# Column softmax weights turned in blocks by VectorE and moved between partitions by 16 transfers, in place of TensorE transposes

**Trace summary.** One profiled execution on the slowest core, in us unless ns is written; L12 is line 12 of the kernel. 1 busy time (PEld: TensorE's weight loads), 2 busy tenths in 40 slices (PEclk: granted clock), 3 DMA queues, 4 the chain that ended last, 5 costly groups with the idle time before them and its releaser, 6 DMA issues.

```text
span 1115.9 us, 18680 instructions
## 1 busy us (share of the span) xinstructions
PE 1091.7 (98%) x6754; PEld 885.3 (79%) x6755; DVE 640.9 (57%) x1431; ACT 406.4 (36%) x856; POOL 201.3 (18%) x298
## 2 busy tenths in 40 slices
PE   6999999999999999999999999999999999999997
PEld 3777777777777777777777889889998989888896
DVE  7685574765855855856755577654333336376242
ACT  4344343443443443534433555241121124244121
POOL 1100011020020020020200303523232232333331
PEclk9999999999999999999999999999999999999999
DMA  9499296495792991920131201557121123644110
GB/s 338 138 286 254 82 296 197 143 303 129 207 295 74 271 296 53 288 90 1 39 76 45 88 1 49 130 159 197 38 57 39 55 57 70 184 94 139 40 51 27
DMA packets 75123, 150.03 MB, mean 134 GB/s; under 512 B 13343, under 2 KB 14623, under 8 KB 75040
## 3 DMA queue, kind: packets, MB, share of 16 engines
q1 hardware_dynamic: 61808, 115.47, 37.0%
q0 software_dynamic: 13248, 33.71, 10.1%
HBM read 131.24 MB, written 92.01 MB: 200 GB/s over the span
## 4 chain that ended last, share of the span: by engine, by line
PE 78%; DVE 11%; DMA 4%; ACT 3%; issue 2%; POOL 1%; DVEq 0%; SPq 0%; POOLq 0%; ACTq 0%
PE bank L524 25%; PE bank L526 24%; PE bank L525 24%; PE bank L557 2%; DMA rows_dram<-y_buf,row_i 2%; DVE g_buf L1201 2%; DMA raw<-w_dram 1%; DVE gT_lo L1211 1%; PE bank L575 1%; ACT gT_hi L949 1%; PE bank L602 1%; DVE w_lo L1377 1%; ACT g_buf L941 1%; ACT sent_by_tile L919 1%; PE bank L535 1%
## 5 line engine op out<-in xcount | busy, mean ns | idle before, releaser
L524 PE MATMUL bank<-wout_lo,gT_hi 128*128 128x512 f32 x544 | 214.2, 394 | 0.0
L526 PE MATMUL bank<-wout_hi,gT_hi 128*128 128x512 f32 x544 | 212.4, 390 | 0.0
L525 PE MATMUL bank<-wout_hi,gT_lo 128*128 128x512 f32 x544 | 212.1, 390 | 0.0
L1201 DVE TENSOR_TENSOR g_buf<-g_buf,bank 128x512 f32<-128x512 f32 (+1 forms) x144 | 94.0, 653 | 98.9 <-ACT g_buf L941 98.8
L524 PE MATMUL bank<-xgT_lo,w_hi 128*128 128x256 f32 x512 | 144.8, 283 | 1.8 <-DVE hT_lo L1520 0.9
L526 PE MATMUL bank<-xgT_hi,w_hi 128*128 128x256 f32 x512 | 144.1, 281 | 0.0
L525 PE MATMUL bank<-xgT_hi,w_lo 128*128 128x256 f32 x512 | 144.0, 281 | 0.0
L949 ACT CAST gT_hi<-g_buf 128x512 fp32r<-128x512 f32 (+1 forms) x144 | 86.0, 597 | 155.3 <-DVE g_buf L1201 155.2
L417 POOL DMA_INDIRECT rows_dram<-y_buf,row_i x34 | 34.8, 1024 | 544.5 <-DVE row_i L1324 524.3
L1211 DVE TENSOR_TENSOR gT_lo<-g_buf,gT_hi 128x512 fp32r<-128x512 f32 (+1 forms) x144 | 95.3, 662 | 64.9 <-ACT gT_hi L949 63.4
L1039 ACT ACTIVATE hT_hi<-bank 128x256 fp32r<-128x256 f32 x128 | 48.9, 383 | 220.4 <-PE bank L526 220.3
(11 more groups left out here) (225 smaller groups left out, 1729.2 us busy)
## 6 DMA issues: line engine op xcount, KB each, us to landing
rows_dram<-x_in_dram SPq DMA_DIRECT2D x17, 4128.0 KB, 27.2
xq<-rows_dram POOLq DMA_DIRECT2D x88, 128.0 KB, 2.8
raw<-w_dram SPq DMA_DIRECT2D x20, 512.0 KB, 8.0
raw<-w_dram SPq DMA_DIRECT2D x10, 1024.0 KB, 11.6
X<-x_in_dram SPq DMA_DIRECT2D x8, 1024.0 KB, 12.6
XT<-xT_in_dram SPq DMA_DIRECT2D x7, 1024.0 KB, 5.7
win<-w_in_dram SPq DMA_DIRECT2D x4, 1024.0 KB, 13.0
y_buf<-w_out_dram POOLq DMA_DIRECT2D x6, 512.0 KB, 6.7
```

Source lines behind the costliest of these rows:

```text
L524: pe.matmul(o, l_hi, r_lo, start=first, stop=False)
L525: pe.matmul(o, l_lo, r_hi, start=False, stop=False)
L526: return pe.matmul(o, l_hi, r_hi, start=False, stop=last)
L1201: dve.tensor_tensor(g_buf[:, n, 0:w], g_buf[:, n, 0:w], up_b[n][:, 0:w], ALU.max).then_inc(g_ready, 1)
```

**Old kernel.**

| | before |
|---|---|
| median of 3 runs | 1116.44 us (1115.91 to 1118.62) |
| profiled execution, its own time | 1117.57 us |
| span of the profile | 1115.9 us |
| PE busy | 1091.7 us (98%) |
| DVE busy | 640.9 us (57%) |
| ACT busy | 406.4 us (36%) |
| mean granted TensorE clock | 0.997 of full speed |
| queue q1 (SyncE's transfers) | 115.47 MB, 37.0% of 16 engines' span |

**Computes.**

```python
# x: (B=8, H=8, S=512, D=64)   state: (8, 8, Ns=32, 64)
scores = scale * x @ state.T;   a  = softmax(scores)      # over 32 states
xread = a @ state
scores2 = scale * state @ x.T;  a2 = softmax(scores2)     # over 512 tokens
sread = a2 @ x
x = concat([xread, sread], axis=2) -> (B*(S+Ns), H*D)
h = x @ w_in;  x = max(0.01 * h, h) @ w_out               # 512 -> 2048 -> 512
e = argmax(x @ w_gate)
out = gate_w * eom[e] * (relu(x @ w1[e]) @ w2[e])         # 512 -> 1024 -> 512
```

**Change tried.** From batch 1 on, TensorE's 8 transposes of `a2T` and VectorE's two copies of them go away. VectorE turns `a2T` in blocks of 32x32 at step 9 into `a2_blocks` (in the memory of `aT_lo`), and SyncE issues 16 transfers of 32 partitions each that put the blocks back into `a2T` with tokens on the partitions; `read_states` at step 13 waits for them and takes its weights from there. The transfers stand in SyncE's queue between the load of XT and the clears. The second half of the row softmax is moved one step later (step 10 to 12 in place of 9 to 11), the turn of its first half is put behind the split of step 10, and `a_lo` also waits for the 16 transfers. Batch 0 is as before.

```diff
--- before.py
+++ after.py
@@ -60,7 +60,9 @@
         v_hi = [at(f"v_hi{n}", [P, 2, VW], f32r) for n in range(2)]
         v_lo = [at(f"v_lo{n}", [P, 2, VW], f32r) for n in range(2)]
         aT_hi = [at(f"aT_hi{n}", [P, 2, S], f32r) for n in range(2)]
+        aT_lo_at = cursor[0]
         aT_lo = [at(f"aT_lo{n}", [P, 2, S], f32r) for n in range(2)]
+        a2_blocks = [at(f"a2_blocks{n}", [P, 16, 2, NS], fp32, offset=aT_lo_at + 8 * S * n) for n in range(2)]
         win = at("win", [P, DC, FF1], fp32)
         wout_hi = at("wout_hi", [P, F1, DM], f32r)
         wout_lo = at("wout_lo", [P, F1, DM], f32r)
@@ -194,6 +196,7 @@
         scT_ready, max2_ready, exp2_done, a2T_ready = sem("scT_ready"), sem("max2_ready"), sem("exp2_done"), sem("a2T_ready")
         sc_turned, sc_shifted, exp1_done, a_ready, a_turned = sem("sc_turned"), sem("sc_shifted"), sem("exp1_done"), sem("a_ready"), sem("a_turned")
         aT_hi_done, aT_lo_done, a2_ps, a2_ready = sem("aT_hi_done"), sem("aT_lo_done"), sem("a2_ps"), sem("a2_ready")
+        a2_blocks_ready, a2_rows_in = sem("a2_blocks_ready"), sem("a2_rows_in")
         sread_ps, read_kept, read_turned, sread_kept = sem("sread_ps"), sem("read_kept"), sem("read_turned"), sem("sread_kept")
         v_ps, v_hi_done, v_lo_done = sem("v_ps"), sem("v_hi_done"), sem("v_lo_done")
         att_step = sem("att_step")
@@ -261,6 +264,8 @@
         def win_chunk(f):
             return win[:, :, P * f:P * f + P].rearrange("p (i j) n -> p i j n", i=2)
 
+        a2_rows = a2T[:, :, :].rearrange("p g s -> p (g s)").rearrange("p (t c n) -> p t c n", t=4, c=DC)
+
         def blocks_of(r):
             return y_blocks if r < B - 1 else late_blocks
 
@@ -309,6 +314,13 @@
                 for k in range(4):
                     sp.dma_start(wg_blocks[NS * k:NS * k + NS, :].rearrange("p (q n) -> p q n", q=4 * DC)[:, :, WG * (k % 2):WG * (k % 2) + WG],
                                  w_gates.rearrange("(q j) n -> j q n", j=NS)).then_inc(wg_blocks_in, 16)
+
+            def move_a2(a):
+                sp.wait_ge(a2_blocks_ready, 2 * a)
+                for c in range(DC):
+                    blocks = a2_blocks[a % 2][NS * c:NS * c + NS].rearrange("p (t q) g n -> p t q (g n)", t=4)
+                    for q in range(DC):
+                        sp.dma_start(a2_rows[NS * q:NS * q + NS, :, c, :], blocks[:, :, q, :]).then_inc(a2_rows_in, 16)
 
             first_xT = xT_in[0:1].rearrange("o c p s -> p (o c) s")
             sp.dma_start(XT[:, :, 0:S // 2], first_xT[:, :, 0:S // 2]).then_inc(XT_half_in, 16)
@@ -334,6 +346,8 @@
                 if b + 2 < B:
                     sp.wait_ge(scT_ready, b + 2)
                     load_XT(b + 2)
+                move_a2(b + 1)
+                if b + 2 < B:
                     clear_pair(b, 3 * b)
                     clear_pair(b, 3 * b + 1)
                     sp.wait_ge(v_ps, NV * b + NV)
@@ -565,14 +579,19 @@
                 last.then_inc(a2_ps, 1)
 
             def read_states(a):
-                pe.wait_ge(a2_ready, 2 * a + 2)
+                if a == 0:
+                    pe.wait_ge(a2_ready, 2)
+                    weights = a_flat
+                else:
+                    pe.wait_ge(a2_rows_in, 16 * DC * DC * a)
+                    weights = a2T[:, :, :].rearrange("p g s -> p (g s)")
                 pe.wait_ge(X_in_s, 16 * a + 16)
                 for u in range(2):
                     for t in range(4):
                         for i in range(2):
                             c = 2 * u + i
                             q = 2 * P * t + 2 * NS * c
-                            last = pe.matmul(aux[0][D * i:D * i + D, P * u:P * u + P], a_flat[:, q:q + 2 * NS], X[:, t, P * c:P * c + P],
+                            last = pe.matmul(aux[0][D * i:D * i + D, P * u:P * u + P], weights[:, q:q + 2 * NS], X[:, t, P * c:P * c + P],
                                              start=(t == 0), stop=(t == 3))
                 last.then_inc(sread_ps, 1)
 
@@ -734,8 +753,6 @@
                     pe.wait_ge(v_lo_done, v_count(b, 3, 1))
                     if r is not None:
                         pe.wait_ge(rank_read, r + 2)
-                    flip_a2(a, 0, aux[0])
-                    flip_a2(a, 1, aux[1])
                 elif f == 13 and a is not None:
                     read_states(a)
                 elif f == 14 and a is not None:
@@ -929,8 +946,8 @@
                 a, r = b + 1 if b < B - 1 else None, b - 1 if b > 0 else None
                 if r is not None and f == 4:
                     keep_parts(r)
-                elif a is not None and f in (9, 10):
-                    exp_rows(a, f - 9)
+                elif a is not None and f in (9, 11):
+                    exp_rows(a, f // 2 - 4)
 
             def g_step(b, f):
                 w, n = width(b), f % 2
@@ -1137,7 +1154,7 @@
 
             def max_rows(a, p):
                 dve.wait_ge(sc_turned, 2 * (a - 1) + p + 1)
-                step = Steps(dve, att_step, att_base(a) + 6 + p, 1)
+                step = Steps(dve, att_step, att_base(a) + 6 + 4 * p, 1)
                 s3 = a_buf[:, p, :].rearrange("p (h n) -> p h n", n=NS)
                 step(dve.reduce_max(max1[p], s3, AX.X))
                 dve.tensor_tensor(s3, s3, max1[p].rearrange("p (h o) -> p h o", o=1).broadcast_to([P, 16, NS]),
@@ -1146,7 +1163,7 @@
             def norm_rows(a, p):
                 dve.wait_ge(exp1_done, 2 * a + p + 1)
                 a3 = a_buf[:, p, :].rearrange("p (h n) -> p h n", n=NS)
-                step = Steps(dve, att_step, att_base(a) + (8 if a else 4) + 3 * p, 3)
+                step = Steps(dve, att_step, att_base(a) + (7 + 4 * p if a else 4 + 3 * p), 3)
                 step(dve.reduce_sum(sum1[p], a3, AX.X))
                 step(dve.tensor_scalar(sum1[p], sum1[p], 1e-9, None, ALU.add))
                 step(dve.reciprocal(sum1[p], sum1[p]))
@@ -1155,6 +1172,10 @@
             def turn_rows(a, g):
                 dve.wait_ge(a_ready, 2 * a + g + 1)
                 dve.transpose(scT[:, g, :], a_buf[:, g, :]).then_inc(a_turned, 1)
+
+            def turn_a2(a, g):
+                dve.wait_ge(a2T_ready, 2 * a + g + 1)
+                dve.transpose(a2_blocks[a % 2][:, :, g, :], a2T[:, g, :].rearrange("p (k n) -> p k n", n=NS)).then_inc(a2_blocks_ready, 1)
 
             def keep_a2(a, g, of):
                 dve.wait_ge(a_turned, 2 * a + 2)
@@ -1174,6 +1195,8 @@
                 dve.tensor_copy(sread[64:P, :, NS * a:NS * a + NS], s4[64:P, :, NS:2 * NS]).then_inc(sread_kept, 1)
 
             def a_lo(a, g):
+                if a > 0 and g == 0:
+                    dve.wait_ge(a2_rows_in, 16 * DC * DC * a)
                 dve.wait_ge(aT_hi_done, 2 * a + g + 1)
                 dve.tensor_tensor(aT_lo[a % 2][:, g, :], scT[:, g, :], aT_hi[a % 2][:, g, :].bitcast(fp32), ALU.subtract).then_inc(aT_lo_done, 1)
 
@@ -1185,11 +1208,9 @@
             def beside_g(a, f):
                 if f == 8:
                     norm_T(a, 0)
-                elif f == 9:
+                elif f == 10:
                     max_rows(a, 1)
-                elif f == 10:
-                    turn_rows(a, 0)
-                elif f == 11:
+                elif f == 12:
                     turn_rows(a, 1)
                 elif f == 13:
                     a_lo(a, 0)
@@ -1443,8 +1464,12 @@
                             norm_T(a, 1)
                             max_rows(a, 0)
                         elif f == 9:
+                            turn_a2(a, 0)
+                            turn_a2(a, 1)
                             norm_rows(a, 0)
                         elif f == 10:
+                            turn_rows(a, 0)
+                        elif f == 11:
                             norm_rows(a, 1)
                     if b < B and f in (2, 6, 10) and (b, f) != (0, 2):
                         v_rest(b, (f + 2) // 4)
@@ -1462,10 +1487,7 @@
                     elif f == 13:
                         token_numbers()
                     if a is not None:
-                        if f == 12:
-                            keep_a2(a, 0, aux[0])
-                            keep_a2(a, 1, aux[1])
-                        elif f == 13:
+                        if f == 13:
                             a_lo(a, 1)
                             keep_read(a)
                     if r is not None and f == (14 if b < B else 10):
```

**Effect.** The edit cost 1.7% of the run time.

The changed kernel takes 1134.15 us (median; 1131.14 to 1137.61) against 1116.26 us beside it: a ratio of 1.0166, interval 1.0151 to 1.0182. It is slower by 17.9 us, outside the forecast range. The ratios in this document are taken over all fast runs and differ from the quotient of the two medians by up to 0.0006.

The account below looks back on a forecast made before the run. TensorE was taken to bound the dense layers; seven layers about 0.9 us shorter save 6.2 us, with VectorE even and the later clears absorbed, giving 1110.5 us, 8 times in 10 between 1107 and 1121.

Parts of the forecast that it names:

- What it doesn't have to do there comes straight off the end: TensorE, dense layers, 100 to 550 us: without 8 transposes a layer is about 0.9 us shorter, seven layers 6.2 us.
- The transfers take 8 to 12 us and land just in time: SyncE's 16 transfers after step 9: 8 to 12 us, landed by 385 to 388 us, ahead of read_states at 390.2.
- The rival that I priced: Step 13: packets take 16 to 17 us, TensorE waits 2 to 3 us per layer, near 1127 us; slower by over 0.3%: 0.25.
- The clears start 12 us later, and the queue's idle 20 us absorb that: SyncE's queue, each layer: clears start some 12 us later behind the 16 transfers; 20 us of idle queue absorbs it.
- VectorE's part is even: VectorE: two PSUM copies (1.29 us for both) go, two block transposes of about 0.70 us each come; softmax still before step 13.

**Why the prediction was wrong.**

The forecast was 1110.5 us, faster by 0.5%; the change made the kernel slower, by 1.66% (1.51 to 1.82).

**The main cause is the place of the 16 transfers in SyncE's queue.** They, and SyncE's wait for the turned blocks, stand ahead of the layer's 4,128 KB clears, which then start 22.4 us behind the load of XT instead of 0.4 us. With the clears moved behind the layer's row scatter, and all else as changed, the kernel took 1119.66 us (ratio 1.0042 instead of 1.0166): three quarters of the loss go. That run is no return to the old order: it puts the clears behind the scatter, where before one clear and the rest of two others ran beside it. Late clears put into the kernel before, with nothing else changed, cost 0.68%, mostly through the gate blocks; the rest of the three quarters came only together with the scatter's later issue, which is VectorE's part. Time from the scores of one layer to those of the next, in us, from the timelines of TensorE (a layer is 77.3 us long before, not some 73; the profiled execution of the changed kernel took 1137.61 us, 3.5 us above its median, so its column is on the long side):

| layers | before | after | after, clears moved | after, clears moved and waits later |
|---|---|---|---|---|
| 0 to 1 | 77.38 | 82.52 | 76.37 | 76.42 |
| 1 to 2 | 77.43 | 81.70 | 78.11 | 77.41 |
| 2 to 3 | 77.85 | 79.05 | 78.07 | 77.40 |
| 3 to 4 | 77.30 | 78.91 | 78.07 | 77.39 |
| 4 to 5 | 77.30 | 81.88 | 78.02 | 77.41 |
| 5 to 6 | 77.30 | 79.21 | 78.30 | 77.69 |

Between the kernel after and the same with the clears moved lie 16.3 us, 11.4 us of them stops of TensorE (3.76 for the gate blocks, 7.66 at five layer starts). The other 4.9 us follow from the rows where a stop was long: 6.15 us for a stop of 3.76, 3.59 for 2.17, 3.86 for 2.62, but 0.98, 0.84 and 0.91 for stops of 1.04, 0.87 and 0.96.

Step by step:

- *"What it doesn't have to do there comes straight off the end", 0.9 us a layer.* The mechanism was right. Over the six intervals of the table the kernel with the clears moved takes 2.4 us more than before and holds five stops of 1.4 us at step 12 (7.3 us), so 4.9 us went, 0.8 us a layer.
- *The transfers take 8 to 12 us and land just in time.* Nearly right: 10.7 us of issue and 1.9 us to the landing of the last, 12.6 us in all, 3.6 us ahead of their reader; TensorE had stood 1.4 us at step 12 by then. The rival that I priced, TensorE waiting at step 13 for them, did not occur.
- *The clears start 12 us later, and the queue's idle 20 us absorb that.* This is the step that failed, twice over. The clears start 22 us later and not 12: the forecast counted the issue of the transfers and left out that SyncE first stands 11.2 us until the blocks are turned. And the idle time says that the queue catches up by the end of the layer; it says nothing of what has to be through in the middle of it. The queue did catch up (its engines' share is 0.00 from 452 to 455 us, before the next load of XT), and the loss came all the same, since two things had less slack than that. The gate blocks (layer 0) went out at 100.97 instead of 83.58 us, since the issue of stT alone, behind the clears and ahead of the gate blocks, took 15.9 us (0.60 us in the kernel with the clears moved). They are read at 109.7 us, and TensorE stood for 3.76 us. With these four transfers ahead of the clears, the changed kernel took 1124.97 us (ratio 1.0085): half of the loss.

  The other is POOL's row scatter, which ran beside clears that had begun late. Where the clears were out of its way it landed in 3.1 us (median), after the change in 8.2, before in 7.0. Before, it came just before its reader: the copies of y waited for it in three layers and held TensorE up once, for 0.57 us. After, it was issued 1.8 us later in its layer (VectorE's part) and its last transfer took about 1 us longer, and TensorE stood 0.9 to 2.6 us at five layer starts. The lateness of the clears alone, put into the kernel before by a single wait, costs 0.68% (0.51 to 0.85).
- *VectorE's part is even: two copies (1.29 us) go, two transposes of 0.70 us come.* The sum is right (DVE 640.9 and 640.5 us) and the step is wrong: the copies went from step 12, behind the ranks, and the transposes came at step 9, ahead of them. Before the change VectorE has no idle time from step 8 to the ranks at step 12 (after it, two gaps of 0.69 us), so what is put in there moves the ranks and the low parts of v by nearly its own length. Before the change (timeline of DVE, step 9, where `turn_a2` now stands between the first two rows) the one starts as the other ends:

```profile
374.18 0.68 DVE L1211 TENSOR_TENSOR gT_lo<-g_buf,gT_hi 128x512 fp32r<-128x512 f32 x1
374.78 0.68 DVE L1150 TENSOR_REDUCE small<-a_buf 128x16 f32<-128x512 f32 x1
...
385.48 0.19 DVE L1292 TENSOR_TENSOR edif<-before,bank 128x32 f32<-128x32 f32 x1
```

  The last row is the reading of the ranks at step 12, done 0.3 us before TensorE began the transposes (385.99 us): that was all the slack. After the change they are read at 399.13 us, 24.5 us behind the layer's scores instead of 22.7, when TensorE has stood since 398.02:

```profile
399.13 0.19 DVE L1313 TENSOR_TENSOR edif<-before,bank 128x32 f32<-128x32 f32 x1
```

  That is 1.4 us in six layers, 8.7 us. The step of the row softmax is the smaller part: put alone into the kernel before it made stops of 0.43 us and 0.19% (0.09 to 0.28); with it taken back out of the changed kernel, stops of 1.11 us a layer stayed, with the block transposes as the only difference on VectorE ahead of them. That these make the 1.11 us is concluded from this; no run moved them to another step.

With the clears moved and TensorE's waits put a step later, the kernel took 1115.92 us (ratio 1.0007, 0.9997 to 1.0016). The table shows why it isn't 1110: the first interval, where no batch is routed and VectorE has time, is 1 us shorter than before; in the others TensorE stops 0.85 us at step 14 instead, for a copy that VectorE makes late. So even without the queue's part the change has no gain here: what TensorE is spared, VectorE's lateness takes. The forecast put both the queue's order and VectorE's at nothing; what failed is the mechanism and not a size alone.

What stays open: why the landing of the scatter beside late clears is only 1 us longer than beside those of before, and how the five stops split between that and its later issue. With the softmax back at its old steps they were 3.9 us instead of 7.7, with the gate blocks early 5.2 us; no run separated the two cleanly.

**What to carry to other kernels.**

A transfer put into a queue delays all that stands behind it; ask of each of these, not of the queue's idle time, when it is read, and how long the issue of a small one behind large ones takes. Weigh an engine's work by the step it falls in: moving 1.3 us of VectorE from behind a value that TensorE waits for to ahead of it went with a stop of 1.1 us in each of six layers, though the engine is 57% busy. And a bottleneck engine that is spared work gains only as far as every engine that feeds it in the same stretch has slack.

**What the runs showed of the hardware.**

TensorE's clock fell with the longer stops only. Windows of 6 us after the change (the columns are us, then busy time and count of PE, PEld, DVE, ACT and POOL, the granted clock, the DMA share and GB/s):

```profile
424.00:430.00 6.00, 3.62 (x10) 2.92 (x11) 4.29 (x7) 3.91 (x7) 0.00 (x0) 0.72 1.07 299
430.00:436.00 6.00, 6.00 (x39) 4.02 (x38) 5.20 (x9) 2.29 (x4) 0.00 (x0) 1.00 1.06 308
112.00:118.00 6.00, 4.52 (x70) 3.68 (x71) 0.00 (x0) 0.00 (x0) 0.00 (x0) 0.50 0.88 220
186.00:192.00 6.00, 5.73 (x18) 4.47 (x18) 3.98 (x7) 2.84 (x5) 0.00 (x0) 0.72 1.06 268
```

Around the stop of 3.76 us (109.72 to 113.48) the window from 112 to 118 was wholly at the lower level, 1.2 GHz; behind the stops of 2.62 and 2.17 us the clock was low in part of one window (0.72); and over the 6 us from each of the nine shorter ones (0.9 to 1.6 us) it was 1.00. That fits the intervals: the stops of 3.76, 2.62 and 2.17 us cost 1.2 to 2.4 us more than their length, the short ones nothing. The Trainium skill, "TensorE: Matmul & The Clock Gate", section "Part 1: The HAM clock gate", says that the gate passes half or all of the pulses by how busy TensorE has recently been; the two levels agree with that, 0.43 us from matmul to matmul behind the long stop against 0.23.

The 16 transfers took 10.3 to 11.6 us to issue, 0.64 to 0.72 us each for 128 pieces of 256 bytes, and landed 1.9 us after issue (median), in a queue with no clears. The Trainium skill, "DMA: Bandwidth & Descriptors", section "Anatomy of one DMA — SWDGE (gpsimd) path", gives about 2.0 us as the fixed cost of a DMA issued from GpSimd; the 1.9 us of these, issued from SyncE, are near it. The issue is what adds up, and it holds up all that the engine issues next. It depends on what stands ahead: the four transfers of the gate blocks took 8.6 us to issue behind the clears and 2.2 us ahead of them.

A transfer issued from another engine's queue does not stand behind the clears, but shares the DMA engines with them: POOL's scatter landed in 3.1 us (median) without clears beside it and the slowest of a layer in 9.3 to 11.1 us with them (five layers of the changed kernel). The Trainium skill, "DMA: Bandwidth & Descriptors", section "Queues, rings and completion order", says that a DMA engine takes turns between the queues that have work; the longer landing fits that, though no run shows the turns.
